# Output-weight mixes of the layer phase rounded in two pieces instead of four

## The diff under test

The pieces of a unit's rounding and rest now depend on the unit. Units below 7 (those whose rest GpSimd takes in the attention phase) keep four pieces of 2, 2, 2 and 1 mixes; the nine later ones have two pieces, of 4 and 3 mixes. The counts of `prep_out_rounded` and `prep_out_split` that the stores and rests wait for are recounted by a new helper, `parts_before`.

```diff
         PREP_PARTS = (slice(0, 2), slice(2, 4), slice(4, 6), slice(6, MIXES))
+        LATE_PARTS = (slice(0, 4), slice(4, MIXES))
+
+        def parts_of(unit):
+            return PREP_PARTS if unit < QUADS - 1 else LATE_PARTS
+
+        def parts_before(unit):
+            return sum(len(parts_of(n)) for n in range(unit))
...
             def store_prep_high(layer, u):
-                sp.wait_ge(prep_out_rounded, len(PREP_PARTS) * (QUADS * layer + u + 1))
+                sp.wait_ge(prep_out_rounded, parts_before(QUADS * layer + u + 1))
...
             def store_prep_low(layer, u):
-                sp.wait_ge(prep_out_split, len(PREP_PARTS) * (QUADS * layer + u + 1))
+                sp.wait_ge(prep_out_split, parts_before(QUADS * layer + u + 1))
...
             def round_prep(layer, u, n):
-                mixes = PREP_PARTS[n]
+                mixes = parts_of(unit)[n]
...
                     if unit < LATE_UNITS and part == 1:
-                        for n in range(len(PREP_PARTS)):
+                        for n in range(len(LATE_PARTS)):
                             round_prep(*late_unit(unit), n)
...
             def rest_prep(layer, u):          # VectorE, the late units
-                for n, mixes in enumerate(PREP_PARTS):
-                    dve.wait_ge(prep_out_rounded, len(PREP_PARTS) * (QUADS * layer + u) + n + 1)
+                for n, mixes in enumerate(LATE_PARTS):
+                    dve.wait_ge(prep_out_rounded, parts_before(QUADS * layer + u) + n + 1)
...
             def rest_prep(u):                 # GpSimd, the units of the attention phase
-                    pool.wait_ge(prep_out_rounded, len(PREP_PARTS) * u + n + 1)
+                    pool.wait_ge(prep_out_rounded, parts_before(u) + n + 1)
```

## The computation

```python
scores = scale * q @ k.T
scores = where(scores >= max(scores) - tau, scores, -1e9)
x = softmax(scores) @ v                 # (2304, 512) over all heads
h = x @ moe_w_in                        # 512 -> 2048
x = (h * tanh(softplus(h))) @ moe_w_out # 2048 -> 512
h = x @ moe2_w_in
out = (h * clip(h + 3, 0, 6) / 6) @ moe2_w_out
```

## Baseline

| | before |
|---|---|
| median of 3 runs | 1040.82 us (1039.7 to 1042.05) |
| profiled execution, its own time | 1039.75 us |
| its span in the profile | 1037.8 us |
| TensorE matmul (PE) busy | 1017.1 us (98%) |
| VectorE (DVE) busy | 864.2 us (83%) |
| ScalarE (ACT) busy | 639.7 us (62%) |
| GpSimd (POOL) busy | 548.1 us (53%) |
| granted TensorE clock | 1.0 |

### Its profile

One profiled execution on the slowest core, in us unless ns is written; L12 is line 12 of the kernel. 1 busy time (PEld: TensorE's weight loads), 2 busy tenths in 40 slices (PEclk: granted clock), 3 DMA queues, 4 the chain that ended last, 5 costly groups with the idle time before them and its releaser, 6 DMA issues.

```text
span 1037.8 us, 20190 instructions
## 1 busy us (share of the span) xinstructions
PE 1017.1 (98%) x6984; PEld 928.0 (89%) x6984; DVE 864.2 (83%) x1712; ACT 639.7 (62%) x1209; POOL 548.1 (53%) x578
## 2 busy tenths in 40 slices
PE   5999999999999999999999999999999999999998
PEld 4777777777778999999999999999999999999998
DVE  7888888888875999789997999867996779967884
ACT  5767777778874566455665566555564556555543
POOL 6898898899974830278005750178003850078200
PEclk9999999999999999999999999999999999999999
DMA  6375466467434889589894889643795447753674
GB/s 184 113 218 178 141 214 193 142 205 211 137 113 167 279 298 366 179 269 312 285 392 147 273 303 344 227 147 130 254 310 178 145 170 279 258 172 108 223 244 162
DMA packets 137571, 224.92 MB, mean 217 GB/s; under 512 B 9728, under 2 KB 77824, under 8 KB 137472
## 3 DMA queue, kind: packets, MB, share of 16 engines
q1 hardware_dynamic: 137472, 223.65, 64.8%
HBM read 173.02 MB, written 50.59 MB: 215 GB/s over the span
## 4 chain that ended last, share of the span: by engine, by line
PE 72%; DVE 13%; ACT 6%; issue 5%; DMA 1%; DVEq 0%; ACTq 0%
PE banks L590 7%; PE banks L648 7%; PE banks L606 6%; PE banks L760 6%; PE banks L759 6%; PE banks L758 6%; PE banks L766 5%; PE banks L767 5%; PE banks L768 5%; PE banks L723 5%; PE banks L725 5%; PE banks L724 5%; ACT relu L921 3%; PE banks L657 2%; DVE first_kept L1121 2%
## 5 line engine op out<-in xcount | busy, mean ns | idle before, releaser
L1386 POOL TENSOR_TENSOR ring<-raw,ring 128x256 fp32r<-128x256 f32 x336 | 280.6, 871 | 385.0 <-ACT ring L886 385.0
L723 PE MATMUL banks<-x_high,ring 128*128 128x384 f32 x672 | 228.0, 339 | 3.9 <-ACT first_kept L898 1.7
L725 PE MATMUL banks<-x_high,ring 128*128 128x384 f32 x672 | 225.0, 335 | 0.0
L724 PE MATMUL banks<-x_low,ring 128*128 128x384 f32 x672 | 224.9, 335 | 0.0
L759 PE MATMUL banks<-ring,g_high 128*128 128x256 f32 x504 | 142.6, 283 | 0.0
L760 PE MATMUL banks<-ring,g_low 128*128 128x256 f32 x504 | 142.6, 283 | 0.0
L758 PE MATMUL banks<-ring,g_high 128*128 128x256 f32 x504 | 142.6, 283 | 0.0
L1061 DVE TENSOR_REDUCE neg_max<-banks 128x1 f32<-128x576 f32 x144 | 107.8, 749 | 41.0 <-PE banks L590 38.8
L723 PEld LDWEIGHTS banks<-x_high,ring 128*128 128x128 f32 x672 | 126.1, 188 | 14.2 <-issue 9.4
L724 PEld LDWEIGHTS banks<-x_low,ring 128*128 128x128 f32 x672 | 126.2, 188 | 0.0
L725 PEld LDWEIGHTS banks<-x_high,ring 128*128 128x128 f32 x672 | 126.2, 188 | 0.0
(11 more groups left out here) (104 smaller groups left out, 2245.4 us busy)
## 6 DMA issues: line engine op xcount, KB each, us to landing
ring<-w_out_mix SPq DMA_DIRECT2D x168, 512.0 KB, 5.1
raw<-w_in_mix SPq DMA_DIRECT2D x48, 896.0 KB, 5.8
w_in_mix<-prep_in SPq DMA_DIRECT2D x18, 896.0 KB, 4.9
w_out_mix<-prep_high SPq DMA_DIRECT2D x16, 896.0 KB, 4.4
w_out_mix<-prep_low SPq DMA_DIRECT2D x16, 896.0 KB, 6.5
q_raw<-qT SPq DMA_DIRECT2D x64, 144.0 KB, 2.9
k_raw<-kT SPq DMA_DIRECT2D x64, 144.0 KB, 3.0
prep_in<-w_in SPq DMA_DIRECT2D x64, 128.0 KB, 3.1
```

Of the source, the lines that this page charges most:

```text
L723: nc.tensor.matmul(dst, w[:, 0, cols], high, start=(t == 0 and m < 4), stop=False, skip_group_check=True)
L724: nc.tensor.matmul(dst, w[:, 0, cols], low, start=False, stop=False, skip_group_check=True)
L725: mm = nc.tensor.matmul(dst, w[:, 1, cols], high, start=False, stop=(t == KH - 1), skip_group_check=True)
L1386: nc.gpsimd.tensor_tensor(ring_slot(slot)[:, 1, :], raw[q % 2][:, m, :], f32(ring_slot(slot)[:, 0, :]), ALU.subtract).then_inc(w_low_ready, 1)
```

## A guess before measuring

TensorE was taken to bound the first layer's rounds; saving less late start gave 0 to 0.1 us for each of three waits, under 0.3 us in all, so no change: 1040.6 us, 8 times in 10 between 1039.2 and 1041.8 us.

## Timing with the edit

Change in run time: -0.74%.

| | before | after |
|---|---|---|
| median of 6 runs | 1041.14 us (1039.7 to 1042.05) | 1033.49 us (1032.34 to 1034.65) |
| ratio | | 0.9926, 95% interval 0.9914 to 0.9939 |
| profiled execution / its span | 1039.75 / 1037.8 us | 1033.58 / 1031.8 us |
| VectorE busy | 864.2 us | 856.7 us |
| ScalarE busy | 639.7 us | 638.0 us |

The kernel became faster by 0.74%, which on the median before is 7.7 us (6.4 to 9.0 us). The three waits of the earlier trace rows are gone: from 318 to 700 us the view of TensorE's waits is empty after the change.

What follows compares the result with a forecast made beforehand.

Steps and rivals of the forecast that it cites:

- TensorE bounds the first layer, and VectorE reaches its path only at a few spots: First layer's rounds, 318 to 640 us: TensorE's matmuls wait on VectorE's chain only three times, about 0.56 us each.
- The fixed part of a rest beside GpSimd, estimated at 0.25 us: Late units' four rests, 4.34 us: size-independent part 0.16 us unhindered, perhaps nearer 0.25 us; 0.3 to 0.5 us saved a unit.
- The later start, 0.4 us: First rest waits for four mixes, ready near 354.0 us, not 353.55 us; VectorE starts about 0.4 us later, offsetting the saving.
- Three places, 1.7 us at most: TensorE's three waits for the first block's copy, one a round: 0 to 0.1 us each; all gone gives only 1.7 us.
- ScalarE's saving of some 0.3 us a unit is worth nothing: Rounding of the nine late units: some 0.3 us a unit saved, on an engine with idle time.
- The way to the other side: Longer VectorE instructions beside GpSimd's save nothing; TensorE waits 0.4 us more three times: 1042.2 us; slower by over 0.2%: 0.06.

## Review

### Why the prediction was wrong

The prediction said no change, 1040.6 us, since VectorE would win at most 0.1 us in each of three places. The main cause of the measured 7.7 us is that VectorE's rests and GpSimd's subtractions take turns, one instruction each, where both run: there each rest paid a GpSimd turn of 0.54 us, and two rests fewer save 1.2 us for a unit. TensorE won it in five places: behind the unit of the fifth quad in all three rounds, and behind that of the second quad in the second and third. Five times 1.2 us and 0.59 us at one wait for a weight load are nearly all of the 6.8 us by which the first layer's matmuls ran quicker, paired one by one between the traces before and after; the medians' 7.7 us (6.4 to 9.0) are the same within their interval. With the rests alone in two pieces the kernel took 1034.22 us, and with the rounding alone in two pieces 1040.54 us beside 1040.88 us for the kernel before.

- **TensorE bounds the first layer, and VectorE reaches its path only at a few spots:** the first half was right, TensorE is busy nearly throughout and wins what VectorE wins in front of it. The few spots were wrong: VectorE held it up in nearly every quad from the third on, as said below.
- **The fixed part of a rest beside GpSimd, estimated at 0.25 us:** this is the step that failed first. The trace had 4.34 us for four rests. The prediction called that over twice what unhindered instructions give; its own figures give about 2.5 us (four times 0.16 us and 1.03 ns for each of 1792 elements), and unhindered rests measured 2.22 us, so it was 1.7 times by the first and nearly twice by the second. I then spread the excess mostly over the elements. It belongs to the instructions. Where both engines alternate, rests of 512 elements start 1.14 us apart (449.94, 451.08, 452.23 us); with GpSimd writing zeros instead they start 0.60 us apart (447.55, 448.15 us). The turn is the difference, 0.54 us, whatever the length of the rest. Four turns are 2.16 us, and 4.39 us less 2.22 us for the same four rests with zeros instead is 2.17 us; two turns are 1.08 us, and 3.17 less 2.09 us is 1.08 us. Two turns and 0.13 us of plain fixed cost make the saving: 1.21 us, where 0.3 to 0.5 us was forecast. (The plain fixed cost is 0.07 us a rest and not 0.16 us: rests drawn 0.68 us long start 0.60 us apart, so part of what durations show is overlap.)
- **The later start, 0.4 us:** its size was right, 0.41 us, its price wrong. In the second quads ScalarE had rounded before VectorE came free; in the fifth VectorE stood still while GpSimd took the turn that it would have taken anyway. The kernel with only the rounding in two pieces shows it: 0.41 us late, 3.90 us instead of 4.34 us, no change in time. So nothing was to be set against the saving, and the net was 1.2 us a place, not 0 to 0.1 us.
- **Three places, 1.7 us at most:** wrong. The waits view counts only TensorE's idle time beyond the modelled end of the matmul before. The six quads from the third on in the second round took 46.58 us against 43.68 us of pure matmuls, a loss of 2.9 us, of which the view showed one wait of 0.56 us. VectorE set the pace of all six, with 0.3 us lost in most, 0.6 us in the third quad and 1.1 us in the sixth. So the units of the second quads counted too, which the prediction had left out: with two pieces for those alone the kernel won 2.5 us, and for those of the fifth quads alone 3.5 us. Of the other three units it was right that nothing hangs on them: their rests meet no GpSimd instruction, and the two kernels' gains in the upward quads leave at most 0.11 us a round for them.
- **ScalarE's saving of some 0.3 us a unit is worth nothing:** right, as the kernel with only the rounding changed shows; the saving itself was 0.19 us (1.97 to 1.78 us).
- **The way to the other side** (longer rests save nothing beside GpSimd, and TensorE pays the late start in full): the opposite happened on both counts.

The Trainium skill, SBUF — State Buffer, section Who interferes with whom, states that a VectorE instruction with two SBUF inputs contends with a GpSimd instruction that reads SBUF, not with one that only writes it. The trace agrees: an add of 384 elements with both inputs in SBUF is 0.97 us beside GpSimd's subtractions and 0.55 us beside zeros that GpSimd writes, and the rests, both of whose inputs are in SBUF, are 1.22 us beside subtractions and 0.69 us in the kernels where GpSimd writes zeros instead. The adds with one input in PSUM keep 0.56 us beside the same subtractions.

Not settled: the 0.59 us of the first round's downward part. TensorE waited there for a load of mixed weights, in the kernel before and in the one with only the rounding changed (1.0 us there), and not in the others, the four-piece kernel with zeros among them. It was gone with two pieces in the second quads alone and in the fifth quads alone. In three of these kernels (the rests alone in two pieces, and the two just named) smaller waits for such loads, 0.17 to 0.39 us in all, appeared in the second round's downward part, where the kernel before had none. Whether the change took that wait away, or a shift of some tenths of a us, wasn't tried.

### What to carry to other kernels

Where VectorE and GpSimd both read SBUF with two-input instructions at the same time, count instructions before elements: each one of the critical engine pays for one instruction of the other (here 0.54 us, for one that takes 0.69 us from start to start when alone), so make those longer and fewer. A piece that then starts later needn't cost anything: here 0.41 us fell into the other engine's turn. Before merging, look at single instructions of both engines in the timeline; starts that alternate are the sign. And measure what TensorE can win by the time of a fixed number of matmuls against the same number undisturbed (here 7.28 us for 42), not by its idle time.

### What the runs showed of the hardware

- VectorE and GpSimd alternate one to one when both have such instructions queued: VectorE's rests in the second quads paid 0.54 us each for a 128x256 subtraction of GpSimd, at 256, 512, 768 and 1024 elements alike (0.95, 1.22, 1.49 and 1.76 us against 0.42, 0.68, 0.95 and 1.22 us with GpSimd writing zeros). GpSimd's subtraction grew from 1.19 us beside a rest of 512 elements to 1.72 us beside one of 1024; beside VectorE's adds with only one input in SBUF it was 0.74 us.
- A GpSimd instruction that only writes (zeros here) takes no turn: an add with both inputs in SBUF took 0.55 us beside it and 0.97 us beside subtractions.
- An engine's wait for such a turn isn't shown as idle: it is inside the instruction's recorded duration.
- TensorE's short waits hide inside its busy time: 2.9 us lost in 46.58 us, with 0.74 us shown as idle.
